# Moving weight splits and key/query preparation to other places in the slots of a fused attention and MLP kernel

## What was changed

Three things are moved, and no operation is added or taken away. The preparations 1 to 4 go from slots 1, 3, 5, 7 to slots 2, 4, 6, 8, and some blocks of the first layer's weights go one slot earlier. On ScalarE `split_new` (preparation, and the second layer's weights) always comes before the slot's second exponential; before, this was so only for slots below q = 31, and behind that it came near the slot's end. On VectorE `split_w` comes before the last two rank operations and no longer behind `at(3 * n + 2)`.

```diff
-PREP_SLOT = (-1, 1, 3, 5, 7, 10, 12, 15, 17, 28, 30, 32, 38, 41, 44, 47)
+PREP_SLOT = (-1, 2, 4, 6, 8, 10, 12, 15, 17, 28, 30, 32, 38, 41, 44, 47)
...
-W1_SLOT = [-1, 0, 0, 1, 2, 2, 3, 4, 4, 5, 6, 6, 7, 8, 8, 9]
+W1_SLOT = [-1, 0, 0, 1, 1, 2, 3, 3, 4, 5, 5, 6, 7, 7, 8, 9]
...
                 copy_at(q)
                 hi_at(q)
-                if q < UP_POS[0]:
-                    split_new(n)
+                split_new(n)
                 if here:
                     exponentiate(n, 1)
                 curve_at(q + 1)
...
                 hi_at(q + 1)
                 split_ahead(n)
-                if q >= UP_POS[0]:
-                    split_new(n)
                 curve_at(q + 2)
...
                     scale_pv(n - 2)
+                for i in range(2 * WBLOCKS):
+                    if W_SLOT[i] == n:
+                        split_w(i)
                 both(5)
                 both(6)
                 at(3 * n + 2)
-                for i in range(2 * WBLOCKS):
-                    if W_SLOT[i] == n:
-                        split_w(i)
```

## What the kernel has to compute

```python
def _attn_ref(q, k, v):                       # 4 batches, 8 heads, 576 tokens, 64 wide
    scores = scale * np.matmul(q, k.transpose(0, 1, 3, 2))
    kth = np.partition(scores, -top_k, axis=-1)[..., -top_k:-top_k + 1]   # top_k = 32
    scores = np.where(scores >= kth, scores, -1000000000.0)
    attn = np.exp(scores - np.max(scores, axis=-1, keepdims=True))
    attn = attn / (np.sum(attn, axis=-1, keepdims=True) + 1e-09)
    return np.matmul(attn, v)

def _moe_ref(x, w_in, w_out):                 # x 2304 x 512, w_in 512 x 2048, w_out 2048 x 512
    h = x @ w_in
    g = np.where(h >= 1, h, np.where(h <= -1, 0.0, (h + 1) ** 2 / 4))
    return g @ w_out

def _moe2_ref(x, w_in, w_out):
    h = np.maximum(x @ w_in, 0.0)
    return h * h @ w_out

x = attention output as (2304, 512);  x = _moe_ref(x, ...);  return _moe2_ref(x, ...)
```

## Baseline

| what | value |
|---|---|
| median of three runs | 1258.23 us |
| profiled execution, its own time | 1258.23 us |
| its span in the trace | 1256.4 us, mean granted TensorE clock 0.975 |
| busy: TensorE, VectorE, ScalarE, GpSimd | 95%, 68%, 64%, 60% |
| VectorE busy, 30 to 60, 60 to 90, 90 to 120 us | 28.08, 30.00, 29.16 us |
| TensorE busy, 420 to 480, 900 to 1000 us | 60.00, 100.00 us |
| waits of VectorE for ScalarE's `w_in` (L1002 for L694) | 6.6 us in 3 times |
| waits of GpSimd for ScalarE's `kq_hi` (L1066 for L686) | 16.7 us in 14 times |
| wait of TensorE's `y_ps` for VectorE's `w_out` (L634 for L1002) | 3.1 us, once |
| staging DMA of a weight block, issue to landing | 4.6 us median |

### Its profile

The page is one execution under the profiler, slowest core; times in us unless marked ns, Lnnn a source line. Parts: engine busy times, 40 slices in busy tenths (PEclk is TensorE's granted clock), DMA queues, the critical chain, the costliest instruction groups (busy, mean ns, idle before and its releaser), DMA issues.

```text
span 1256.4 us, 24445 instructions
## 1 busy us (share of the span) xinstructions
PE 1193.2 (95%) x8760; PEld 1128.0 (90%) x8760; DVE 851.6 (68%) x1884; ACT 799.7 (64%) x1788; POOL 749.2 (60%) x620
## 2 busy tenths in 40 slices
PE   6878889999989999999999999999999999999998
PEld 3667889998889999999999999999999999999997
DVE  7999999999877799999999987868730111110000
ACT  7887666776756666767766665666554665554443
POOL 6767787878767767767666766656652222222222
PEclk9767999999989999999999999999999999999999
DMA  6766978568879932334458831456349300870000
GB/s 250 282 252 223 337 278 301 198 233 301 288 265 367 383 128 97 126 109 142 135 174 299 291 120 39 150 176 208 101 148 369 145 35 4 314 287 18 18 17 17
DMA packets 94920, 239.53 MB, mean 191 GB/s; under 512 B 7760, under 2 KB 46672, under 8 KB 82512
## 3 DMA queue, kind: packets, MB, share of 16 engines
q1 hardware_dynamic: 94800, 237.98, 53.1%
HBM read 166.12 MB, written 71.83 MB: 189 GB/s over the span
## 4 chain that ended last, share of the span: by engine, by line
PE 68%; POOL 12%; DVE 6%; ACT 6%; issue 5%; DMA 1%; SPq 1%; ACTq 0%; POOLq 0%
PE h_ps L613 20%; PE y_ps L634 14%; PE y_ps L628 12%; PE score_ps L613 6%; PE pv_ps L572 5%; POOL s_sb L1083 4%; PE tr_ps L545 4%; POOL prob L1088 4%; DVE top L920 3%; PE score_ps L510 3%; DVE rest L922 2%; POOL w_out L1074 1%; POOL kq_lo L1066 1%; POOL g_lo L1101 1%; PE pv_ps L584 1%
## 5 line engine op out<-in xcount | busy, mean ns | idle before, releaser
L1101 POOL TENSOR_TENSOR g_lo<-rg,g_hi 128x256 fp32r<-128x256 f32 x288 | 215.5, 748 | 407.4 <-ACT g_hi L823 227.9
L613 PE MATMUL h_ps<-xt_hi,w_in 128*128 128x256 f32 x1880 | 390.6, 291 | 2.0 <-DVE xt_lo L968 1.7
L613 PEld LDWEIGHTS h_ps<-xt_hi,w_in 128*128 128x128 f32 x1880 | 309.3, 191 | 4.3 <-issue 2.1
L920 DVE MAX8 top<-rest 128x8 f32<-128x576 f32 x432 | 304.5, 745 | 0.4
L613 PE MATMUL h_ps<-xt_lo,w_in 128*128 128x256 f32 x940 | 266.0, 283 | 0.0
L1083 POOL TENSOR_SCALAR s_sb<-s_sb,top 128x576 f32<-128x576 f32 x126 | 228.2, 1811 | 43.5 <-DVE top L920 43.5
L628 PE MATMUL y_ps<-g_hi,w_out 128*128 128x256 f32 x1152 | 231.8, 284 | 0.7 <-ACT ys L789 0.4
L922 DVE MATCH_REPLACE8 rest<-top,rest 128x576 f32<-128x576 f32 x288 | 211.5, 741 | 0.0
L634 PE MATMUL y_ps<-w_out,g_hi 128*128 128x512 f32 x576 | 203.8, 395 | 3.8 <-DVE w_out L1002 3.1
L1088 POOL TENSOR_TENSOR prob<-s_sb,prob 128x576 f32<-128x576 f32 x128 | 182.7, 1430 | 15.4 <-ACT s_sb L749 4.4
L628 PEld LDWEIGHTS y_ps<-g_hi,w_out 128*128 128x128 f32 x1152 | 189.6, 192 | 2.1 <-issue 0.6
(11 more groups left out here) (90 smaller groups left out, 2076.1 us busy)
## 6 DMA issues: line engine op xcount, KB each, us to landing
w_in<-w_scratch SPq DMA_DIRECT2D x32, 1024.0 KB, 6.5
w_out<-w_scratch SPq DMA_DIRECT2D x32, 1024.0 KB, 7.9
ks<-kq_scratch SPq DMA_DIRECT2D x46, 576.0 KB, 6.0
qs<-kq_scratch SPq DMA_DIRECT2D x152, 128.0 KB, 4.2
w_scratch<-w_in SPq DMA_DIRECT2D x16, 1024.0 KB, 8.2
w_scratch<-w_out SPq DMA_DIRECT2D x16, 1024.0 KB, 8.1
v_sb<-in_vv_dram SPq DMA_DIRECT2D x48, 325.0 KB, 5.9
stage<-in_w_dram SPq DMA_DIRECT2D x24, 512.0 KB, 4.6
```

The costliest lines, as they stand in the source:

```text
L613: last = pe.matmul(h_bank(k), wi[:, f // 2, w, m, cols], x[:, m, :], start=(m == 0 and n == 0), stop=(m == KT - 1 and n == 2))
L920: dve.max(best, src[:, :]).then_inc(rank_step, 1)
L1101: pool.tensor_tensor(g_lo[k % 2][:, :], g_sb[k % 2][:, :], g_hi[k % 2][:, :].bitcast(F32), ALU.subtract).then_inc(g_lo_done, 1)
```

## Expected

TensorE was taken as busy without a gap from about 420 us, so earlier savings or losses reach the end; -3.5 - 3.0 + 1.5 - 0.5 = -5.5 us gave 1252.7 us, range 1246 to 1260 us.

## Measured

The edit cost 0.53% of the run time.

The changed kernel takes 1265.38 us (median of 8 runs, 1262.71 to 1268.21) against 1258.95 us before, a ratio of 1.0053 with a 95% interval of 1.0043 to 1.0063: it is slower by 6.4 us. Its profiled execution took 1263.37 us with a span of 1261.6 us, 5.2 us more than the span before.

The account below looks back on a forecast made before the run.

Parts of the forecast that it names:

- the price of the early slots: Slots 1 to 9: spreading preparation and weight slots differently is worth 0 to 1 us, counted as 0.5 us gained.
- The terms of the two orders: Where second-layer weights are split: -3.5 us for GpSimd, -3.0 us for slot 28, +1.5 us for ScalarE's earlier splits.
- The rival I named: Ten slots with second-layer weights: ScalarE stalls 1 to 2 us in most for unlanded blocks, giving 1264 us; slower 0.14.
- the very block that the prediction pointed to: Weight block issued at 300.45 us, taking about 4.6 us to land, while ScalarE would want it at 303.37 us.
- GpSimd's gain: At the slot's end, parting GpSimd's score comparison (2.92 us, 1.71 elsewhere) from VectorE's split saves about 3.5 us over three slots.
- ScalarE's earlier splits: Second exponential, activation and g_hi(q+1) come 1 to 2 us later in the same slot, counted as a 1.5 us loss.
- The gain in slot 28: VectorE's earlier split of the last block returns 2 us of TensorE's 3.1 us wait and 1 us of slow clock.

## Review

### Why the prediction was wrong

I forecast 1252.7 us, 0.4% faster; it is 1265.4, 0.5% slower, and outside the range of 1246 to 1260 us.

**The main cause is one entry of a table.** Weight block 4 was moved from slot 2 to slot 1, and ScalarE splits such blocks one slot ahead, so it reaches this one in slot 0. Its staging DMA was issued at 16.13 us, and ScalarE waited 5.05 us for it with the copies of the next scores behind it in its program. VectorE, which ranks them, starts slot 3 at 42.06 us and not at 37.06 us. With this entry alone put back the kernel takes 1261.6 us, 3.8 us less; with this entry alone changed in the kernel before the wait is 7.23 us and the time 1267.2 us, 8.2 us more. Of the other 2.6 us the new orders on ScalarE and VectorE, tried alone, cost 0.7 us, which is not clear of noise. That leaves 1.9 us for the other table entries with the orders in place; they were not tried by themselves.

**The step that failed: the price of the early slots.** I read that VectorE is idle only about 2 us between 30 and 120 us and concluded that spreading the early work differently is worth 0 to 1 us, counted as a gain of 0.5. With both tables alone changed the kernel is 2.7 us slower; with the new orders in place the tables cost 5.7 us. Little idle time bounds a gain and not a loss. Where the bounding engine has no slack, a new wait before it goes through nearly whole: waits of ScalarE of 4.32, 5.05 and 7.23 us in three kernels made VectorE begin slot 3 by 4.2, 5.0 and 6.8 us later. In the changed kernel slot 10 still begins 4.6 us late. And since TensorE has next to no gaps from 420 us on, the last slot, 71, begins 5.1 us late. What was missing is one question to the trace: when does each block land, and when would ScalarE now ask for it? In the kernel before the next staging of that buffer was issued at 19.63 us (16.13 us in the changed one) for a split at 26.86 us, so a place at 17.4 us could not be served.

**The terms of the two orders failed by about as much.** In the sum they stood at -3.5 for GpSimd, -3.0 for slot 28 and +1.5 for ScalarE, together a gain of 5.0 us; both orders with the old tables cost 0.7 us. Between the 5.5 us of gain that I forecast and the 6.4 us of loss lie 11.9 us, then: 5.7 are the orders', and 6.2 the tables'. The next paragraphs take these terms one by one.

**The rival I named was the right mechanism in the wrong stretch.** I put a block that has not landed into the ten slots with second-layer weights, 1 to 2 us in most of them, 1264 us in all. There it happened once, 2.48 us at 315 us, for the very block that the prediction pointed to. It happened in slot 0 as well, where I had not looked. The time given for that way, 1264 us, is near the 1265.4 measured, but not by that sum; that it is near is luck.

**GpSimd's gain was moved, not won.** I took 3.5 us off for GpSimd's comparison of scores, which met VectorE's weight split. It did drop from 2.92 to 1.73 us. But the split now meets GpSimd's own weight split, which grows from 2.37 to 3.38 us, and to 3.36 and 3.39 us in two further slots. In the four slots between 235 and 315 us where the comparison had been slow, weight split and comparison together took 20.7 us and now take 19.4: about 1.3 us saved on GpSimd, most of it in one slot, where now nothing meets. The sum forgot that the operation must stand beside something else in its new place. The Trainium skill, "SBUF — State Buffer", section "SBUF: two separate sides", says that a VectorE instruction with two SBUF inputs and a GpSimd instruction that reads SBUF take a shared port pair in turns, the later one blocked outright. The trace agrees in size: VectorE's split ran from 246.60 to 248.29 us, GpSimd's began at 247.16 us, 1.1 us before that end, and took 1.0 us more than the 2.37 us that it takes elsewhere. Which of the two came first the start times do not always tell: in the kernel before, GpSimd's comparison is put at 242.18 us and VectorE's split at 242.40 us, and yet the comparison was the one that grew.

**ScalarE's earlier splits: mechanism right, size short.** I counted 1.5 us. ScalarE's move alone costs 4.3 us: in slots 12, 15 and 17 the preparation delays the activation on which VectorE waits in the middle of its ranking (5.2 us of such waits from 120 to 225 us, 1.9 before), and one block has not landed (2.3 us). I had looked only at the slots with weights and missed the preparation slots.

**The gain in slot 28 is there, about as forecast.** I had counted 2 us of TensorE's 3.1 us wait for the last weight block, and 1 us of slow clock behind it. The wait and the slow group of matmuls (2.90 us against 1.39) are gone, and the clock from 300 to 360 us is 1.00 and no longer 0.94. With both orders and the old tables slots 28 and 30 together are 4.1 us shorter than before, which takes back part of what the slots ahead of them had lost. That all of the 4.1 us come from this wait was not tried by itself.

**The two orders need each other.** VectorE's move alone costs 3.6 us, since it then waits 19.2 us for high parts that ScalarE makes at its slot's end; ScalarE's alone costs 4.3; both together 0.7 us, with an interval that reaches no change. The prediction took them as separate terms of one sum.

**What stays open.** The spans of the profiled executions nearly add up: tables alone +3.5, orders alone +1.8, both +5.2 us. The medians do not: +2.7, +0.7 and +6.4 us, so 3.0 us appear only with both together. The changed kernel's profiled run, 1263.4 us, is 2.0 us under its own median, and no trace shows what the slower of its runs do. The size of the main cause is as open: putting block 4 back is worth 3.8 us by medians, 4.75 us at slot 3 in the traces, and 2.6 us at their end, since the kernel with the block put back then loses more in slots 4, 5 and 17. It lies between 2.6 and 4.8 us.

### What to carry to other kernels

Before work is moved earlier in an in-order program, put the time at which its input lands beside the time at which the engine will now ask for it, for every block and the first slots above all, where the queue is still full of first loads. A bounding engine that is never idle means that there is little to win there and everything to lose. Price an operation's contention at its new place as well as at its old one, and move both halves of a producer and consumer pair or neither.

### What the runs showed of the hardware

- The half-megabyte load of block 4 was issued at 16.13, 15.85 and 19.56 us in three kernels, and ScalarE could go on at 22.52, 21.69 and 24.33 us: 6.4, 5.8 and 4.8 us from issue to use. The load issued earlier took longer, so moving the issue up by 3.4 us brought only 1.8 us.
- VectorE's split of 128x1024, with two SBUF inputs, takes 1.21 us. Where GpSimd's own split of that size was under way at its start it took 1.51 us (from 283.68 us) and 2.55 us (from 296.11 us), both in the kernel before, and both times it ended 1.1 us after GpSimd's had ended: as if it had run only behind it.
- The same pair can go the other way. VectorE's split from 242.40 us took its usual 1.21 us, and GpSimd's comparison, recorded from 242.18 us, took 2.95 us and not 1.73: it ended 1.5 us after VectorE's split. So recorded starts 0.2 us apart do not say which of the two will lose.
